# Layer 1's second product on plain f32 operands for the first token block of a two-layer MLP kernel

## The edit

For block 0 (the first 16 chunks) layer 1's second product takes two plain f32 matmuls with g as VectorE wrote it and the weights as loaded, in place of five fp32r ones on split parts. They stand two chunks behind `layer1_in` in place of four. ScalarE's rounding, GpSimd's low part and GpSimd's sum of two halves of the tail (one of them now never made) fall away for this block. The unsplit weights of layer 1 stay in their slots longer, so the loads of layer 2's output weights into the same slots wait for the matmuls that read them, and their rounding and splitting is moved to later iterations. `keep_busy` issues 15 matmuls in the stretch in place of 45.

```diff
+        PLAIN = NC
+        PLAIN_LAG = 2
         OUT1_LAG = 4
...
-        OUT_HI = {..., 15: ((1, 1),), 16: ((1, 2),), 17: ((1, 3),)}
-        OUT_LO = {..., 13: ((1, 0),), 19: ((1, 1),), 20: ((1, 2),), 21: ((1, 3),)}
+        OUT_HI = {..., 15: ((1, 1),), 20: ((1, 2), (1, 3),)}
+        OUT_LO = {..., 13: ((1, 0),), 16: ((1, 1),), 21: ((1, 2),), 22: ((1, 3),)}
...
-        BUSY = {2: 22, 3: 11, 4: 8, 5: 4}
+        BUSY = {2: 12, 3: 3}
...
+                def stage_out2(half):
+                    sp.wait_ge(out_lo[0], 4 * half + 4)
+                    sp.wait_ge(acc1_added, NW * half + NW)
+                    sp.dma_start(w_slot(out_slot[half]), w_half(w_out2, half)).then_inc(out2_staged[half], 16)
...
+                def layer1_out_plain(c):
+                    p = (s + 1) * NC + c - PLAIN_LAG
+                    if 0 <= p < PLAIN:
+                        if p % NW == 0:
+                            pe.wait_ge(out1_staged[p // NW], 16)
+                        pe.wait_ge(g1_ready, p + 1)
+                        w = out_slot[p // NW][:, 0:NW * D].rearrange("p (c d) -> p c d", c=NW)[:, p % NW, :]
+                        pe.matmul(acc1[0], w[:, 0:P], neg_g[p % 2], start=p == 0, stop=p == NC - 1)
+                        pe.matmul(acc1[1][0:D2, :], w[:, P:D], neg_g[p % 2], start=p == 0, stop=p == NC - 1).then_inc(acc1_added, 1)
...
                     keep_busy(BUSY.get((s + 1) * NC + c, 0))
+                    layer1_out_plain(c)
                     layer1_out(c)
...
                 def g1_round(c):
-                    if has1(s, c, G1_HI_LAG):
+                    if has1(s, c, G1_HI_LAG) and (s + 1) * NC + c - G1_HI_LAG >= PLAIN:
...
                     if has1(s, c, G_LAG):
                         dve.wait_ge(newton_m, count(NC, s + 1, c - G_LAG + 1))
-                        if has1(s, c, G_LAG + 2):
-                            dve.wait_ge(g1_lo_ready, count(NC, s + 1, c - G_LAG - 1))
+                        before = (s + 1) * NC + c - G_LAG - 2
+                        if before >= PLAIN:
+                            dve.wait_ge(g1_lo_ready, before - PLAIN + 1)
+                        elif before >= 0:
+                            dve.wait_ge(acc1_added, before + 1)
```

More of the change, by code:

```diff
@@ L330, in build_program @@
         TAIL_HI = {9: ((1, 0),), 10: ((1, 1),), 13: ((1, 2),), 20: ((1, 3),)}
-        OUT_HI = {1: ((0, 0),), 3: ((0, 1),), 5: ((0, 2),), 7: ((0, 3),), 11: ((1, 0),), 15: ((1, 1),), 16: ((1, 2),), 17: ((1, 3),)}
-        OUT_LO = {2: ((0, 0),), 3: ((0, 1),), 8: ((0, 2),), 9: ((0, 3),), 13: ((1, 0),), 19: ((1, 1),), 20: ((1, 2),), 21: ((1, 3),)}
+        OUT_HI = {1: ((0, 0),), 3: ((0, 1),), 5: ((0, 2),), 7: ((0, 3),), 11: ((1, 0),), 15: ((1, 1),), 20: ((1, 2), (1, 3),)}
+        OUT_LO = {2: ((0, 0),), 3: ((0, 1),), 8: ((0, 2),), 9: ((0, 3),), 13: ((1, 0),), 16: ((1, 1),), 21: ((1, 2),), 22: ((1, 3),)}
         EXP_1, SUM_1, RECIP_1, SCALE_1 = 0, 0, 2, 4
@@ L490, in segment @@
             def segment(s):
+                def stage_out2(half):
+                    sp.wait_ge(out_lo[0], 4 * half + 4)
+                    sp.wait_ge(acc1_added, NW * half + NW)
+                    sp.dma_start(w_slot(out_slot[half]), w_half(w_out2, half)).then_inc(out2_staged[half], 16)
                 if s == -1:
-                    for half in (0, 1):
-                        sp.wait_ge(out_lo[0], 4 * half + 4)
-                        sp.dma_start(w_slot(out_slot[half]), w_half(w_out2, half)).then_inc(out2_staged[half], 16)
+                    stage_out2(0)
                 if s == 0:
@@ L498, in segment @@
                     load_gen(2)
-                if is_block(s):
+                if s == 0:
+                    sp.wait_ge(x2_parts_ready, 1)
+                    sp.dma_start(x2_tail[D2:P, :], x2_tail[0:D2, :]).then_inc(x2_parts_swapped, 16)
+                elif is_block(s):
                     sp.wait_ge(x2_parts_ready, count(1, s, 1))
@@ L525, in segment @@
                     load_mix_w(s + 3, slice(A_TAPS, K), mix_w_b)
+                if s == -1:
+                    stage_out2(1)
                 part = s // 2 + 2
@@ L668, in g1_rest @@
                 def g1_rest(c):
-                    if has1(s, c, G1_LO_LAG):
-                        p = (c - G1_LO_LAG) % 2
-                        pool.wait_ge(g1_hi_ready, count(NC, s + 1, c - G1_LO_LAG + 1))
+                    n = (s + 1) * NC + c - G1_LO_LAG
+                    if PLAIN <= n < CHUNKS:
+                        p = n % 2
+                        pool.wait_ge(g1_hi_ready, n - PLAIN + 1)
                         if has1(s, c, G1_LO_LAG + 2):
@@ L700, in x2_sum @@
                 def x2_sum(c):
-                    if c == X2_SUM and is_block(s):
-                        pool.wait_ge(x2_parts_swapped, count(32, s, 32))
+                    if c == X2_SUM and is_block(s) and s > 0:
+                        pool.wait_ge(x2_parts_swapped, count(32, s, 16))
                         nc.gpsimd.tensor_tensor(x2_tail, x2_tail, x2_swapped, ALU.add).then_inc(x2_tail_ready, 1)
@@ L826, in layer1_in @@
                                       c).then_inc(h1_ready, 1)
-                def layer1_out(c):
[L829 to L832, removed]
+                def layer1_out_plain(c):
[7 more added lines that the diff above has]
+                        pe.matmul(acc1[1][0:D2, :], w[:, P:D], neg_g[p % 2], start=p == 0, stop=p == NC - 1).then_inc(acc1_added, 1)
+                def layer1_out(c):
+                    n = (s + 1) * NC + c - OUT1_LAG
+                    if PLAIN <= n < CHUNKS:
+                        p = n % NC
+                        pe.wait_ge(g1_hi_ready, n - PLAIN + 1)
+                        if p == 0:
                             pe.wait_ge(x2_lo_ready, count(1, s, 1))
-                        if (s == -1 or c < OUT1_LAG and s == 0) and p % 4 == 0:
+                        if n < 2 * NC and p % 4 == 0:
                             pe.wait_ge(out_lo[0], 2 * (p // 4 + 1))
@@ L838, in layer1_out @@
                         if p == 0:
-                            pe.wait_ge(g1_lo_ready, count(NC, s + 1, c - OUT1_LAG + 1))
+                            pe.wait_ge(g1_lo_ready, n - PLAIN + 1)
                             second_main_lo(acc1, w_out[0], g1_lo[p % 2], p)
-                            if has1(s, c, OUT1_LAG + NC):
-                                pe.wait_ge(x2_parts_ready, count(1, s, 1))
+                            pe.wait_ge(x2_parts_ready, count(1, s, 1))
                             second_tail_hi(acc1, w_out[0], g1_hi[p % 2], p)
@@ L1060, in copy_layer1 @@
                             act.wait_ge(x2_tail_lo_ready, count(1, s - 1, 1))
-                        act.activation(x2_tail, acc1[1][:, :], ACT.Copy, scale=-1.0).then_inc(x2_parts_ready, 1)
+                        rows = slice(0, D2 if s == 0 else P)
+                        act.activation(x2_tail[rows, :], acc1[1][rows, :], ACT.Copy, scale=-1.0).then_inc(x2_parts_ready, 1)
                 def round_x2_tail(c):
                     if c == X2_TAIL_HI and is_block(s):
-                        act.wait_ge(x2_tail_ready, count(1, s, 1))
+                        if s == 0:
+                            act.wait_ge(x2_parts_swapped, 16)
+                        else:
+                            act.wait_ge(x2_tail_ready, s)
                         act.copy(x2[s % 2][2][:, :], x2_tail).then_inc(x2_tail_hi_ready, 1)
```

## The computation

```python
def _moe_ref(x, w_in, w_out, a, b):          # layer 1
    h = x @ w_in
    h2 = h * h
    h3 = h2 * h
    P = a[0] + a[1] * h + a[2] * h2 + a[3] * h3
    Q = 1.0 + np.abs(b[0]) * np.abs(h) + np.abs(b[1]) * h2
    g = P / (Q + 1e-06)
    return (g @ w_out).astype(np.float32)

def _moe2_ref(x, w_in, w_out):               # layer 2
    h = x @ w_in
    relu6 = np.clip(h + 3.0, 0.0, 6.0)
    g = h * relu6 / 6.0
    return (g @ w_out).astype(np.float32)
```

## The kernel as it stood

| | before |
|---|---|
| median of 3 runs | 1240.7 us |
| span of the profiled execution | 1236.8 us |
| PE busy | 1200.6 us (97%), 5234 matmuls |
| DVE busy | 1166.7 us (94%) |
| ACT busy | 1169.7 us (95%) |
| POOL busy | 1130.1 us (91%) |
| 90 to 100 us: PE, DVE, ACT, POOL busy, of 10 us | 5.53, 9.68, 9.38, 10.00 |
| 130 to 140 us: PE, DVE, ACT, POOL busy, of 10 us | 10.00, 10.00, 9.90, 9.84 |

### Profiler output for the unedited kernel

One profiled execution on the slowest core, in us unless ns is written; L12 is line 12 of the kernel. 1 busy time (PEld: TensorE's weight loads), 2 busy tenths in 40 slices (PEclk: granted clock), 3 DMA queues, 4 the chain that ended last, 5 costly groups with the idle time before them and its releaser, 6 DMA issues.

```text
span 1236.8 us, 19336 instructions
## 1 busy us (share of the span) xinstructions
PE 1200.6 (97%) x5234; PEld 977.6 (79%) x5234; DVE 1166.7 (94%) x1878; ACT 1169.7 (95%) x2197; POOL 1130.1 (91%) x892
## 2 busy tenths in 40 slices
PE   6977999999999999999999999999999999999998
PEld 4644888888888888888888888888888888888876
DVE  8999999999999999999999999999999999999933
ACT  6899999999999999999999999999999999999954
POOL 7889999999999999999999999999998999966664
PEclk9999999999999999999999999999999999999999
DMA  8763241233223133321412333132333221010000
GB/s 198 177 144 67 51 87 39 55 73 88 60 56 78 39 75 73 73 60 48 94 45 61 73 81 67 44 74 57 68 73 73 61 52 44 14 22 23 5 22 18
DMA packets 64774, 80.79 MB, mean 65 GB/s; under 512 B 15832, under 2 KB 42200, under 8 KB 64408
## 3 DMA queue, kind: packets, MB, share of 16 engines
q1 hardware_dynamic: 63464, 77.59, 27.1%
q0 software_dynamic: 1200, 1.97, 1.3%
HBM read 57.49 MB, written 9.98 MB: 55 GB/s over the span
## 4 chain that ended last, share of the span: by engine, by line
PE 90%; DVE 4%; ACT 2%; issue 2%; POOL 1%; DMA 0%; DVEq 0%; ACTq 0%; POOLq 0%
PE h L757 9%; PE acc L774 9%; PE acc L764 9%; PE acc L771 9%; PE acc L768 9%; PE acc L765 9%; PE h L761 9%; PE h L758 9%; PE h L759 9%; PE h L760 9%; DVE early L1262 1%; DVE early L1256 0%; DVE early L1286 0%; ACT early L1009 0%; DVE q_recip L1270 0%
## 5 line engine op out<-in xcount | busy, mean ns | idle before, releaser
L684 POOL TENSOR_TENSOR g_lo<-late,g_hi 128x512 fp32r<-128x512 f32 x255 | 343.8, 1348 | 57.9 <-ACT g_hi L1046 39.5
L674 POOL TENSOR_TENSOR g_lo<-early,g_hi 128x512 fp32r<-128x512 f32 x256 | 345.5, 1350 | 4.4 <-ACT g_hi L1023 4.4
L757 PE MATMUL h<-x_hi,w_in_hi 128*128 128x512 f32 x511 | 202.5, 396 | 19.9 <-DVE early L1286 18.9
L1294 DVE SCALAR_TENSOR_TENSOR late<-late,h 128x512 f32<-128x512 f32 x256 | 174.9, 683 | 42.2 <-ACT late L1034 40.9
L764 PE MATMUL acc<-g_hi,w_out 128*128 128x512 f32 x512 | 200.9, 392 | 0.8 <-DVE x_lo L1300 0.7
L771 PE MATMUL acc<-g_lo,w_out 128*128 128x512 f32 x512 | 199.9, 391 | 1.4 <-POOL g_lo L674 1.4
L774 PE MATMUL acc<-g_lo,w_out 128*128 128x512 f32 x512 | 199.6, 390 | 1.2 <-POOL g_lo L674 1.2
L765 PE MATMUL acc<-g_hi,w_out 128*128 128x512 f32 x512 | 199.5, 390 | 0.0
L768 PE MATMUL acc<-g_hi,w_out 128*128 128x512 f32 x512 | 199.5, 390 | 0.0
L758 PE MATMUL h<-x_lo,w_in_hi 128*128 128x512 f32 x511 | 199.1, 390 | 0.0
L759 PE MATMUL h<-x_hi,w_in_lo 128*128 128x512 f32 x511 | 199.0, 389 | 0.0
(11 more groups left out here) (114 smaller groups left out, 2415.8 us busy)
## 6 DMA issues: line engine op xcount, KB each, us to landing
mix_w<-mix_weights SPq DMA_DIRECT2D x75, 192.0 KB
mix_w<-mix_weights SPq DMA_DIRECT2D x75, 144.0 KB
x_win<-in_x SPq DMA_DIRECT2D x15, 393.0 KB, 3.1
mix_w<-mix_weights SPq DMA_DIRECT2D x60, 96.0 KB
mix_w<-mix_weights SPq DMA_DIRECT2D x60, 72.0 KB
late<-late SPq DMA_DIRECT2D x32, 128.0 KB, 2.3
out_y<-late SPq DMA_DIRECT2D x16, 256.0 KB, 2.0
x_tail_hi<-tail_hi SPq DMA_DIRECT2D x60, 64.0 KB, 2.0
```

Of the source, the lines that this page charges most:

```text
L674: nc.gpsimd.tensor_tensor(g1_lo[p][:, :], neg_g[p], g1_hi[p][:, :].bitcast(F32), ALU.subtract).then_inc(g1_lo_ready, 1)
L684: nc.gpsimd.tensor_tensor(g2_lo[p][:, :], gate[p], g2_hi[p][:, :].bitcast(F32), ALU.subtract).then_inc(g2_lo_ready, 1)
L757: pe.matmul(out[:, :], w_hi[:, cols], hi[:, :], start=True, stop=False)
```

## Forecast, written ahead of the run

The prediction took the early TensorE, ScalarE and VectorE loop, without slack, to pace the stretch: about +9 us with old stalls absorbed, plus about 0.5 us for roundings, 1240.7 + 9.5 = 1250 us, range 1243 to 1256.

## Measured

Run time went up by 1.5%.

| | before | after |
|---|---|---|
| median | 1240.71 us (4 runs, 1238.79 to 1241.12) | 1259.18 us (4 runs, 1258.38 to 1260.91) |
| span of the profiled execution | 1236.8 us | 1256.6 us |

The ratio is 1.0154 (95% interval 1.014 to 1.0168): 18.5 us slower. The direction was forecast, the size was about half (1250 us, range to 1256). The profiled execution of the kernel before was its fastest (1238.8 us), that of the kernel after too (1258.4 us); so the two profiles lie 19.8 us apart, the medians 18.5 us.

What follows compares the result with a forecast made beforehand.

Steps and rivals of the forecast that it cites:

- What was removed was hardly waited for: Early stretch: VectorE stood 2.4 us for GpSimd's low part and 3.2 us for ScalarE; removal gains 3 us or so.
- Only the early stretch changes: First 20 or so iterations: the change acts there; from about 125 us TensorE is full and nothing changes.
- The loop over two chunks has no slack, and a delay on it counts once in two chunks: Early stretch, TensorE to ScalarE to VectorE: 7.9 us over two chunks, just the 4.0 us a chunk that VectorE needs.
- Two plain matmuls take 1.72 us, so a round of two chunks takes 9.6 us and the stretch loses 9 us: Early loop: pair ahead of the next first product; 4.8 us a chunk in place of 4.29, about +9 us over 17 chunks.
- stalls that I had taken as absorbed: Early stretch: the old stalls, within the 4.29 us average a chunk, counted as absorbed in the about +9 us.
- A lower clock, with fewer fillers, would cost more than forecast: TensorE with fewer filler matmuls: a lower clock would cost more than forecast; no size or chance of its own given.
- the loop's own term: Early stretch: the loop, lengthened by the plain pair, adds about +9 us over 17 chunks.
- Two roundings together in iteration 20 cost 0.5 us: Iteration 20: two roundings put together there add about 0.5 us.

## Afterwards

### Why the prediction was right in direction and wrong in size

The change made the kernel 18.5 us slower, where about 9.5 us were forecast. The main cause, shown: the two plain f32 matmuls of a chunk (the pair) wait for the same g as the first product of a later chunk and stand ahead of it in TensorE's order. So they hold up a loop over TensorE, ScalarE and VectorE that had no slack. With them one chunk further back, behind that product, and nothing else changed, the kernel took 1241.8 us in place of 1259.2 us.

Point by point:

- *What was removed was hardly waited for* (forecast: 3 us of gain, absorbed in the sum). Right that it was little; the 3 us were not seen whole. GpSimd was busy 21.4 us less in the whole run (1130.1 before, 1108.7 after), and with the pair moved behind the first product, and filler matmuls (results unused) in TensorE's idle time, the kernel took 1240.5 us against 1239.9 us of the kernel before. It was 0.7 us ahead by iteration 6 (48.5 against 49.2 us); then TensorE, with the mixing's plain matmuls beside the pair, had 4.5 us of work in an iteration, and 3.2 us were lost by iteration 12. From there to iteration 18 it gained 1.3 us.
- *Only the early stretch changes.* Right. The kernel after is 19.7 us behind at iteration 22, and the two profiled spans end 19.8 us apart.
- *The loop over two chunks has no slack, and a delay on it counts once in two chunks.* Right, and shown without any plain matmul: 1.5 us of filler matmuls behind the same wait in six iterations of the kernel before made it 5.3 us slower, 4.6 of them in these six iterations, and 4.6 were expected.
- *Two plain matmuls take 1.72 us, so a round of two chunks takes 9.6 us and the stretch loses 9 us.* The mechanism was right, the term was too small. The 0.86 us for each came from the mixing's plain matmul. In their own place the pair holds the first product up by 61.42 - 59.36 = 2.06 us, and a round takes 9.9 us. Over eight rounds that is 2.4 us more than forecast, and stalls that I had taken as absorbed make up the rest (the rounds to iterations 14 and 16 take 10.5 and 10.7 us): with fillers enough that the granted clock was 1.00 throughout, iteration 18 comes at 112.1 us in place of 100.1, +12.0 us where +9 were forecast.
- *A lower clock, with fewer fillers, would cost more than forecast.* This is the step that failed: it was named, given no price, and left out of the sum, though the diff itself takes 30 fillers away, and the slower loop then left TensorE idle for over 3 us ahead of a pair (3.25 us at 90 us, 3.19 us at 103 us). The granted clock fell to a mean of 0.69 at 90 to 100 us and 0.50 at 120 to 130 us. With fillers in the idle places alone the kernel took 1253.4 us in place of 1259.2; with more of them, and the two roundings apart, 1251.6. That is 7.6 us, of which the roundings are 0.4: VectorE's steps from iteration 20 to 22 took 9.2 in place of 9.6 us. So about 7 us are the clock. At full clock the time was within the forecast range of 1243 to 1256 us, though the loop's own term was 3 us short.
- *Two roundings together in iteration 20 cost 0.5 us.* Too low: VectorE's step there was 5.35 us against 4.27 us, 1.1 us.

The sum in the end, by iteration 22: 12.0 us of loop, 1.1 us of roundings and, by what is left of the 19.7 us measured, 6.6 us of clock. These are differences of single profiles. The two profiled executions lie 19.8 us apart and the medians 18.5 us, so the terms are no better known than to about 1 us.

The clock seems to have a part in it that feeds itself: the plain pair makes TensorE's wait on the loop longer, the wait lowers the clock, and the lower clock makes the pair, which is on the loop, 3.91 us long in place of 2.06. The Trainium skill, "TensorE: Matmul & The Clock Gate", section "What's actually happening", says that the throttled level is the default and that activity releases it. The trace agrees: 3.25 us of idle time came before the 3.91 us pair, which ran at a granted clock of 0.50, and with 10 more filler matmuls in such an iteration the granted clock stayed at 1.00.

What stays open: whether plain matmuls only outside iterations 6 to 12, where TensorE has no room for them, would beat the kernel before. It was not tried; by VectorE's waits that they could remove (2.4 us for GpSimd, 3.2 us for ScalarE) an estimate is a gain of less than 0.5%. Open too is why the pair costs 2.06 us where the mixing's plain matmul led to 1.72: the runs show the times alone.

### What to carry to other kernels

When an instruction is moved or made longer on an engine that has idle time, ask first what releases it, and what else the same release lets go behind it in that engine's order: idle time ahead of the release is worth nothing to it. Moving the plain matmuls behind the first product was worth 17.4 us, while taking 1.35 us of GpSimd's work out of each of 16 chunks left the kernel, with the pair so moved and fillers added, at the old time (1240.5 against 1239.9 us). And when a change lengthens TensorE's idle gaps or thins out its fillers, price the whole stretch at half clock as well: here that was about 7 us of 18.5.

### What the runs showed of the hardware

- With the pair moved back, a plain f32 matmul of 128x512 cost 0.85 us in the mixing (60.75 to 61.60), but 0.96 and 1.00 us in the pair (62.03, 62.99, 63.99), where the fp32r matmuls cost 0.23 us. The second of the pair, with 64 columns of weights, is no cheaper (1.00 us) than the first with 128 (0.96 us), and leaving it out shortened a round by 1.2 us.
- Five fp32r matmuls (5 x 0.23 = 1.15 us) are less TensorE time than the two f32 matmuls (1.96 us) that replace them.
- In the kernel after, starts of fp32r matmuls of 512 columns stood 0.42 to 0.43 us apart while the granted clock was at its lower level (0.50 at 94.3 to 96.1 us), and 0.23 us at its upper one (1.00 at 96.2 to 100 us):

```profile
95.29 0.63 PE L770 MATMUL h<-x_hi,w_in_lo 128*128 128x512 f32 x1
95.72 0.59 PE L771 MATMUL h<-x_tail_hi,w_in_tail 128*128 128x512 f32 x1
...
98.90 0.40 PE L770 MATMUL h<-x_hi,w_in_lo 128*128 128x512 f32 x1
99.13 0.40 PE L771 MATMUL h<-x_tail_hi,w_in_tail 128*128 128x512 f32 x1
```

  The Trainium skill, "TensorE: Matmul & The Clock Gate", section "Wait — 56ns, not 53.3ns?", gives 426.7 ns and 215.7 ns for matmuls of 512 columns at the two levels. The first agrees; the second is a little under the 0.23 us of this case, in which each matmul has a weight load of its own.
- A few fillers matter even in a stretch that TensorE does not pace: 30 fewer of them, 0.22 to 0.23 us each, made the kernel before 1.8 us slower (1241.5 against 1239.7 us).
